# Reordering three spots of an attention and two-layer feed-forward kernel: pair 7's transposes, pair 18's exponentials, the last copies

## The edit

Three orders are changed. TensorE runs pair 7's transposes and two value products ahead of pair 8's scores, and VectorE's x_lo and mask operations are reordered beside it. ScalarE at step 19 runs pair 18's exponentials ahead of pair 17's x_hi (the condition holds at n = 19 alone). Of the last four output tiles VectorE copies tiles 0 and 2 and ScalarE tiles 1 and 3, where it was the reverse.

```diff
 # store queue
-                    if t == NT - 1 and tb % 2:
-                        sp.wait_ge(odd_copied, tb // 2 + 1)
+                    if t == NT - 1 and tb % 2 == 0:
+                        sp.wait_ge(even_copied, tb // 2 + 1)
...
 # TensorE
             transpose_probs(6)
+            transpose_probs(7)
+            weigh_values(4)
+            weigh_values(5)
             scores(FIRST)
-            transpose_probs(7)
-            for j in range(4, FIRST):
-                weigh_values(j)
+            weigh_values(6)
+            weigh_values(7)
             first_product(0, 0, 2)
...
 # ScalarE
-                for d in (0, 2) if done == LAST else range(4):
+                for d in (1, 3) if done == LAST else range(4):
...
+                late_values = n - LAG1 - 1 > 0 and opens_tile(n - LAG1 - 1)
                 if 1 < n < MIX and n % 2 == 1:
-                    x_hi_part(j)
+                    if not late_values:
+                        x_hi_part(j)
                     if j + 1 < PAIRS:
                         nc.scalar.preload_act_table(ACT.Exp)
                         exponentials(j + 1)
+                    if late_values:
+                        x_hi_part(j)
...
 # VectorE
             x_lo_part(0)
             x_lo_part(1)
+            for j in range(2, 5):
+                x_lo_part(j)
             mask_scores(FIRST, range(1))
-            x_lo_part(2)
-            x_lo_part(3)
+            x_lo_part(5)
             mask_scores(FIRST, range(1, 2))
-            for j in range(4, FIRST):
-                x_lo_part(j)
+            x_lo_part(6)
+            x_lo_part(7)
             mask_scores(FIRST + 1)
...
-            for d in (1, 3):
+            for d in (0, 2):
                 dve.wait_ge(y_mm, 4 * LAST + d + 1)
-                nc.vector.tensor_scalar(result[NT - 1][d][:], y_bank[d], 1.0, None, ALU.mult).then_inc(odd_copied, 1)
+                nc.vector.tensor_scalar(result[NT - 1][d][:], y_bank[d], 1.0, None, ALU.mult).then_inc(even_copied, 1)
```

More of the change, by code:

```diff
@@ L283, in attention_ffn @@
         y_copied = sem("y_copied")
-        odd_copied = sem("odd_copied")
+        even_copied = sem("even_copied")
         y_stored = [sem(f"y_stored{i}") for i in range(4)]
```

## The program it belongs to

```python
def _attn_ref(q, k, v):                       # q, k, v: (2, 8, 768, 64)
    k_sum = k.reshape(B, H, nb, block, D).max(axis=3)
    v_sum = v.reshape(B, H, nb, block, D).mean(axis=3)
    scores_l = scale * np.matmul(q, k.transpose(0, 1, 3, 2))
    scores_s = scale * np.einsum('bhsd,bhnd->bhsn', q, k_sum) + np.log(block)
    scores_l_m = np.where(np.abs(pos[:, None] - pos[None, :]) < window, scores_l, -1000000000.0)
    a = softmax(np.concatenate([scores_l_m, scores_s], axis=-1))
    return np.matmul(a, np.concatenate([v, v_sum], axis=2))
def _moe_ref(x, w_in, w_out):                 # x: (1536, 512), w_in: (512, 2048)
    h = x @ w_in
    return (h * np.cos(h)) @ w_out
def _moe2_ref(x, w_in, w_out):
    h = x @ w_in
    return (h * np.tanh(np.log1p(np.exp(h)))) @ w_out
```

## Baseline

| what | value |
|---|---|
| time, median of 3 runs | 602.39 us (601.34 to 602.5) |
| profiled execution, its time / its span | 602.3 us / 600.2 us |
| TensorE matmul busy (PE) | 589.4 us, 98% |
| VectorE (DVE) / ScalarE (ACT) / GpSimd (POOL) busy | 476.0 / 318.5 / 259.4 us |
| chain that ended last, share on PE | 89% |
| normalisation of pair 7, last instruction (L990) | 24.82 us, lasting 1.09 us |
| ScalarE queue at step 19: x_hi, table load, first exponential | 153.97, 154.36, 155.66 us |

### One profiled run, no edit

One profiled execution on the slowest core, in us unless ns is written; L12 is line 12 of the kernel. 1 busy time (PEld: TensorE's weight loads), 2 busy tenths in 40 slices (PEclk: granted clock), 3 DMA queues, 4 the chain that ended last, 5 costly groups with the idle time before them and its releaser, 6 DMA issues.

```text
span 600.2 us, 9015 instructions
## 1 busy us (share of the span) xinstructions
PE 589.4 (98%) x3312; PEld 472.0 (79%) x3312; DVE 476.0 (79%) x843; ACT 318.5 (53%) x628; POOL 259.4 (43%) x236
## 2 busy tenths in 40 slices
PE   8899999999999999999999999999999999999997
PEld 6677777777777778888887878888888888888885
DVE  6988888888866765778888799999976676777675
ACT  5865666556566652434343754545644444644452
POOL 5778877762322312366776335443322222212210
PEclk9999999999999999999999999999999999999999
DMA  8999313211111000223232100000100000100001
GB/s 304 294 350 308 96 48 100 53 48 39 39 49 46 17 1 6 65 88 96 81 106 87 36 0 1 1 1 1 71 0 1 0 2 1 70 1 1 1 1 70
DMA packets 29035, 38.72 MB, mean 65 GB/s; under 512 B 10816, under 2 KB 15424, under 8 KB 28992
## 3 DMA queue, kind: packets, MB, share of 16 engines
q1 hardware_dynamic: 28992, 38.15, 20.6%
HBM read 34.21 MB, written 3.15 MB: 62 GB/s over the span
## 4 chain that ended last, share of the span: by engine, by line
PE 89%; DVE 4%; DMA 2%; SPq 2%; ACT 1%; issue 1%; DVEq 0%
PE ps L710 41%; PE ps L670 15%; PE ps L672 14%; PE ps L671 14%; DMA q_ring<-q_dram 2%; PE ps L647 2%; PE ps L629 2%; DVE probs L990 1%; PE ps L609 1%; DVE arg L1014 1%; DVE turns L1011 1%; SPq L308 1%; SPq L341 1%; DVE arg L1020 0%; ACT probs L811 0%
## 5 line engine op out<-in xcount | busy, mean ns | idle before, releaser
L670 PE MATMUL ps<-x_hi,win_hi 128*128 128x512 f32 x384 | 153.3, 399 | 0.0
L672 PE MATMUL ps<-x_hi,win_lo 128*128 128x512 f32 x384 | 150.4, 392 | 0.0
L671 PE MATMUL ps<-x_lo,win_hi 128*128 128x512 f32 x384 | 150.0, 391 | 0.0
L497 POOL TENSOR_TENSOR g_lo<-g_raw,g_hi 128x512 fp32r<-128x512 f32 x45 | 64.3, 1429 | 172.0 <-ACT g_hi L856 172.0
L493 POOL TENSOR_TENSOR g_lo<-arg,g_hi 128x512 fp32r<-128x512 f32 x48 | 70.1, 1461 | 94.2 <-ACT g_hi L853 94.2
L911 ACT ACTIVATE arg<-arg,bias_halfpi 128x512 f32<-128x512 f32 x48 | 34.8, 725 | 126.1 <-DVE arg L1022 126.1
L672 PEld LDWEIGHTS ps<-x_hi,win_lo 128*128 128x128 f32 x384 | 72.1, 188 | 16.1
L670 PEld LDWEIGHTS ps<-x_hi,win_hi 128*128 128x128 f32 x384 | 72.1, 188 | 16.0 <-issue 0.2
L671 PEld LDWEIGHTS ps<-x_lo,win_hi 128*128 128x128 f32 x384 | 72.2, 188 | 15.0
L710 PE MATMUL ps<-g_hi,wout_hi 128*128 128x512 f32 x192 | 75.7, 394 | 0.0
L710 PE MATMUL ps<-g_hi,wout_lo 128*128 128x512 f32 x192 | 75.4, 393 | 0.0
(11 more groups left out here) (94 smaller groups left out, 981.8 us busy)
## 6 DMA issues: line engine op xcount, KB each, us to landing
win_raw<-w_in_dram SPq DMA_DIRECT2D x32, 256.0 KB, 2.9
wout_raw<-w_out_dram SPq DMA_DIRECT2D x32, 256.0 KB, 3.6
k_t<-k_dram SPq DMA_DIRECT2D x8, 400.0 KB, 8.5
v_rows<-v_dram SPq DMA_DIRECT2D x4, 768.0 KB, 9.1
keys_ring<-kw_dram SPq DMA_DIRECT2D x16, 192.0 KB, 3.1
v_ring<-vw_dram SPq DMA_DIRECT2D x16, 192.0 KB
out_dram<-result SPq DMA_DIRECT2D x12, 256.0 KB, 2.2
q_ring<-q_dram SPq DMA_DIRECT2D x16, 128.0 KB, 3.3
```

The source lines that it names most:

```text
L497: nc.gpsimd.tensor_tensor(g2_lo[n % 3][:], g_raw[n % 2][:], g2_hi[n % 3][:].bitcast(F32), ALU.subtract).then_inc(g_lo_done, 1)
L670: nc.tensor.matmul(dst, win_hi[c][:, k, :], x_hi[t][k][:], start=(k == 0), stop=False)
L671: nc.tensor.matmul(dst, win_hi[c][:, k, :], x_lo[t][k][:], start=False, stop=False)
L672: last = nc.tensor.matmul(dst, win_lo[c][:, k, :], x_hi[t][k][:], start=False, stop=(k == KD - 1))
```

## On the chip

New time over old: 1.0043, so close to no change.

The changed kernel takes 605.15 us as the median of 6 runs (604.26 to 605.43), the kernel before 602.59 us in its 6 runs (601.34 to 603.1). The ratio is 1.0043, 95% interval [1.0032, 1.0055]: 2.6 us slower, with an interval of 1.9 to 3.3 us. That is twice the 1.3 us forecast, and outside the range of 602.5 to 604.7 us. Both profiled executions are typical: 602.3 us with a span of 600.2 us, and 604.84 us with a span of 602.8 us. The mean granted clock of TensorE over a run was 0.997 in five of the changed kernel's runs and 0.994 in one. About 3 us at half clock in 603 us give such a mean of 0.9975; the mean doesn't say where they lie, only a profile does.

What follows compares the result with a forecast made beforehand. The prediction took TensorE, 98% busy, to bound the kernel. It summed -0.1 (pairs 7 and 8), +1.3 (pair 18) and +0.1 (last copies) to about 1.3 us, 602.4 to 603.7 us, range 602.5 to 604.7.

Steps and rivals of the forecast that it cites:

- The longer wait: TensorE before pair 18's transposes at step 19: normalisation held behind late x_lo, turns and arg; transposes about 1.3 us later.
- about 0.5 us: Wait of pair 19's scores on TensorE for pair 17's x_lo, said to end before the longer one.
- From there TensorE is continuous, so the 1.3 us reaches the end: After pair 18's transposes TensorE was to run without gaps, carrying the whole 1.3 us delay to the kernel's end.
- Pair 7's transposes ahead of pair 8's scores: TensorE at pairs 7 and 8: replacing the 0.86 us q-load wait frees 0.1 to 0.3 us, counted as 0.1 us.
- The last copies: Last output tiles: last tile copied 0.1 us faster, tile 2 0.1 us slower, stores in order; 0 to 0.1 us later.
- The strongest rival: Pair 18's transposes come 0.7 us earlier with the exponentials; kernel takes 601.4 us; faster by over 0.2% had chance 0.05.

## Afterwards

### Why the prediction had the way right and the size wrong

The main cause of the 2.6 us is pair 18's order: put alone on the kernel before, it took 604.10 and 604.20 us against 602.21 and 602.60 us (ratios 1.0032 and 1.0030), and with it alone undone the changed kernel took 602.58 us against 602.21 us (1.0003, interval [0.9989, 1.0018]). Alone it cost 1.9 and 1.6 us; the remaining 0.7 to 0.9 us of the whole change aren't explained. It costs in two ways, a longer wait of TensorE and, in many executions, a stretch at half clock behind it.

- **The longer wait: right.** The prediction had said that VectorE's queue, left as it was, would hold pair 18's normalisation behind pair 17's late x_lo, turns and arg, and that the transposes would start about 1.3 us later. From the last four matmuls of step 17's second product to the transposes of pair 18 the kernel before took 2.70 us. Pair 18's order alone took 3.97 and 3.98 us, and the whole change 3.95 us in a second profile: 1.25 to 1.28 us more. In the first profile of the changed kernel it was 3.60 us, 0.90 us more, because there VectorE was further ahead: x_lo started 0.70 us behind the last four matmuls of step 17's second product, in the other three profiles 1.05 to 1.09 us behind them. There pair 19's scores waited 0.19 us for x_lo, in the other profiles 0.53 to 0.57; "about 0.5 us" had been forecast.
- **"From there TensorE is continuous, so the 1.3 us reaches the end": this step failed.** The wait reached the end, but it didn't come alone. In the first profile of the changed kernel the granted clock behind the wait of 1.69 us fell to half, 1.2 GHz, for some 3 us, and the way from the transposes to the next second product took 4.80 us instead of 3.24, 1.56 us. The prediction's sum had no term for the clock, and gave no reason for leaving it at nothing. The runs at full clock bear this out: with pair 18's order alone they took 603.7 and 603.9 us on average, 1.5 and 1.3 us over the kernel before, which is about the size forecast. With the wait filled by six matmuls, and all orders as changed, the clock stayed full, the same way took 3.24 us, and the kernel 603.99 us. The lowered clock isn't certain: a mean clock of 0.997 or less was seen in 6 of 6 runs of the change at first, in 4 of 10 when it ran again, in 9 of 22 with pair 18's order alone, in 2 of 10 with x_lo moved behind turns and arg on VectorE, in none of 10 with the wait filled, and in 3 of 52 of the kernel before. That it falls behind this wait is seen in two profiles, one of the whole change and one of pair 18's order alone; in the other runs the place isn't recorded. The Trainium skill, "TensorE: Matmul & The Clock Gate", Part 1 (The HAM clock gate), says of the clock that "the default state is throttled, and activity releases the throttle"; the first profile of the changed kernel agrees, with 1.00 before the wait, 0.50 behind it and 1.00 again after 3 us of matmuls.
- **The kernel before had hardly a sign of this cost.** Its profile waited 1.05 us at the same place and kept its full clock. No row of it priced a longer wait; the range should have left more room upward.
- **Pair 7's transposes ahead of pair 8's scores, forecast 0.1 us faster: not shown.** The 0.86 us that TensorE waited for pair 8's q load, from which the gain was read, belonged to that execution. In both profiles of pair 18's order alone, which keeps the old order here, pair 8's scores waited for nothing, and the transposes of pair 7 for 0.19 us. In all profiles with the new order these transposes wait 0.76 us for the normalisation, which ran at 1.10 us. From pair 6's transposes to the last four matmuls of step 17's second product three profiles with the old order took 131.3 to 132.2 us and five with the new one 131.3 to 132.5 us. The profile of the kernel before is also the only one of the eight in which TensorE didn't wait, for 0.5 to 1.2 us, for the copy of pair 8's probabilities. The two parts other than pair 18's gave a ratio of 1.0003.
- **The last copies, forecast 0 to 0.1 us slower: agrees, in one profile of each kernel.** From the start of the last two matmuls to the end of the store queue's issues it took 1.89 us before (595.87 to 597.76) and 1.97 us after (598.43 to 600.40). Tile 3 was copied in 0.59 instead of 0.69 us, and the queue, busy with tile 2, gained nothing by it.
- **The strongest rival had said that the transposes would come 0.7 us earlier with the exponentials.** The exponentials did, but the transposes never followed. Even with x_lo moved behind turns and arg they came 0.74 us later than before, since x_hi and x_lo stood between the exponentials and the normalisation, whose last instruction then started 0.25 us behind GpSimd's g_lo and took 1.53 us instead of 0.66.

Left open: the 0.9 us between the medians of the whole change (605.08) and of pair 18's order alone (604.20), run side by side. The intervals of their ratios overlap, and the share of runs with the lowered clock doesn't explain it. The two profiles of the changed kernel itself reach step 19 1.66 us apart (155.88 and 157.54 us), so it may be chance. An x_lo behind the normalisation on VectorE wasn't run.

### What to carry to other kernels

An early result helps only if the queue of the engine that uses it is reordered too: look at what stands ahead of the user in its queue, and which of it waits for what was made late. A wait of TensorE that grows, here from 1.05 to 1.69 us, may cost more than itself, so a range for such a change needs room for a stretch at half clock. A wait for a load that is seen in one profile isn't a gain to be counted on; it may be gone in the next execution.

### What the runs showed of the hardware

- One and the same wait of 1.69 us, in two executions of pair 18's order alone, was followed once by the full clock (3.25 us from the transposes to the next second product) and once by the half (4.84 us). With six 128x128 float32 matmuls, 1.60 us, in place of the idle time the clock was full in 10 of 10 runs.
- The normalisation's last instruction, 128x480 float32 with two operands in SBUF, and GpSimd's g_lo, a subtraction of 128x512, slow each other down, and the one that starts second pays. Where the normalisation started 0.01 to 0.08 us ahead, it took 0.66 us and g_lo 1.71 to 1.78; where it started 0.02 to 0.25 us behind, it took 1.53 to 1.77 us and g_lo 1.27 to 1.30. Over the eight profiles these are 52 and 13 cases. Where it started further behind it took less, down to 0.9 us at 0.9 us behind. The Trainium skill, "GPSIMD Engine Reference", section 1 (Specifications), lists GpSimd's SBUF interfaces as shared with VectorE, with contention where a VectorE instruction has two SBUF inputs; these durations agree.
